# The narrowing of block 2 by seven products over both batches, with gated sums in the wide stages and weight sums by DMA

## What was changed

The narrowing of block 2 is made for both batches together, by seven products over the two halves of hidden units, the two batches and the two halves of 256 output columns. Each has 8 steps, and a step has six tiles of 128 tokens by 256 columns, in three passes. Products 5 and 4 run between the wide stages of batch 0 and batch 1; products 1, 2, 6, 7 and 3 run at the end. GpSimd forms sums of gated values in the wide stages and VectorE the last of them. The weight sums for both matrices of block 2 are made in DRAM by copying and accumulating DMAs that GpSimd issues during block 1, and are loaded like weights. The parts of products 5 and 4 are stored in DRAM and read back; VectorE puts the parts together.

```diff
-WIDE_FIRST, OUT_FIRST = (8, 16, 24, 40), {2: 32, 3: 48}
-BLOCKS = 56
+WIDE_FIRST, OUT_FIRST = (8, 16, 24, 36), (32, 44)
+BLOCKS = 54
+OUT_ORDER = (5, 4, 1, 2, 6, 7, 3)
+OUT_STEPS, OUT_EARLY = 7 * STEPS, 2 * STEPS
+OUT_AHEAD = 3
+EARLY_RING, LATE_RING = 4, 5
...
+        kept = nc.dram_tensor("kept", (2, 3, P, 2 * QUAD), F32, kind="Internal").ap()
+        w_sum = nc.dram_tensor("w_sum", (5, 2, STEPS, P, QUAD), F32, kind="Internal").ap()
...
         # SyncE: loads
+            if n == WIDE_FIRST[2]:
+                sp.wait_ge(s_added, 48)
...
         # GpSimd
+            def copy_sums(into, source):
+                nc.gpsimd.dma_start(w_sum[into], source).then_inc(s_copied, 16)
+
+            def add_sums(k, into, source):
+                pool.wait_ge(s_copied, 16 * (k + 2))
+                nc.gpsimd.dma_start(w_sum[into], source, accum_op=ALU.add, max_dma_last_dim=8192).then_inc(s_added, 16)
+
+            def first_gated_sum(f):
+                pool.wait_ge(s_gate, gated(2 * STEPS + f, 12))
+                nc.gpsimd.tensor_tensor(pair[0][f][:], pair[0][f][:], pair[0][F1T + f][:], ALU.add).then_inc(s_gsum, 1)
+
+            def next_gated_sums(f):
+                pool.wait_ge(s_gate, gated(3 * STEPS + f, 12))
+                pool.wait_ge(s_glo, OUT_STEP0 + OUT_BEGIN[5] + f + 1)
+                nc.gpsimd.tensor_tensor(pair[0][f][:], pair[0][f][:], pair[1][f][:], ALU.subtract).then_inc(s_gsum, 1)
+                pool.wait_ge(s_glo, OUT_STEP0 + OUT_BEGIN[4] + f + 1)
+                pool.wait_ge(s_gsum, STEPS + 2 * f + 1)
+                nc.gpsimd.tensor_tensor(pair[0][F1T + f][:], pair[0][F1T + f][:], pair[0][f][:], ALU.subtract).then_inc(s_gsum, 1)
...
+                    if q == 0 and f == 0:
+                        copy_sums(slice(0, 2), wq[1:3])
+                        copy_sums(4, wq[0])
...
+                    if q == 0 and f == 6:
+                        add_sums(0, slice(0, 2), wq[0:2])
+                    if q == 1 and f == 1:
+                        pool.wait_ge(s_added, 32)
+                        copy_sums(3, w_sum[2])
+                    if q == 1 and f == 5:
+                        add_sums(2, 3, wq[3])
...
+                    if q == 0 and i == 3:
+                        pool.wait_ge(s_added, 16)
+                        copy_sums(2, w_sum[0])
+                    if q == 0 and i == 11:
+                        add_sums(1, 2, wq[2])
...
         # ScalarE: the high part of a step's gated values, 768 tokens at once
+                nc.scalar.copy(o_hi[out_set(i)][:], factor_pair(i)[:]).then_inc(s_ghi, 1)
...
         # VectorE: the low part, and the putting together
+            def gated_low(i):
+                dve.wait_ge(s_ghi, OUT_STEP0 + i + 1)
+                nc.vector.tensor_tensor(o_lo[out_set(i)][:], factor_pair(i)[:], o_hi[out_set(i)][:].bitcast(F32),
+                                        ALU.subtract).then_inc(s_glo, 1)
...
         # TensorE
-            def out_tile(q, c, f, i):
-                d = hidden_set(q, c, f)
-                par = (OUT_FIRST[q] + f // 2) % 2
-                cols, half = slice(i * P, (i + 1) * P), halves[f % 2]
-                return three_passes(ps[:, DOWN_BANKS[q][c][i], :], g_hi[d][:, cols], g_lo[d][:, cols],
-                                    b_hi[par][:, half], b_lo[par][:, half], f == 0, f == F2T - 1)
+            def out_tile(i, t):
+                f, d, par = i % STEPS, out_set(i), out_block(i) % 2
+                bank = OUT_BANKS[OUT_ORDER[i // STEPS]][t // 2]
+                rows, cols = slice(t * P, (t + 1) * P), slice(i % 4 * QUAD, (i % 4 + 1) * QUAD)
+                return three_passes(ps[:, bank, t % 2 * QUAD:(t % 2 + 1) * QUAD], o_hi[d][:, rows], o_lo[d][:, rows],
+                                    b_hi[par][:, cols], b_lo[par][:, cols], f == 0 and t % 2 == 0, f == STEPS - 1, True)
...
+                for i in range(OUT_EARLY) if q == 2 else range(OUT_EARLY, OUT_STEPS - 2):
+                    out_step(i)
```

More of the change, by code:

```diff
@@ L125 @@
 MIXES = 16
+LATE = 2 * STEPS
+OUT_ORDER = (5, 4, 1, 2, 6, 7, 3)
+OUT_STEPS, OUT_EARLY = 7 * STEPS, 2 * STEPS
+OUT_AHEAD = 3
+EARLY_RING, LATE_RING = 4, 5
+EARLY_MIXES = 11
+OUT_BEGIN = {k: STEPS * i for i, k in enumerate(OUT_ORDER)}
 def block_of(n):
@@ L175, in down_order @@
 def down_order(q):
[L177 to L180, removed]
+    return ([(c, f) for c in range(2) for f in range(2)] + [(c, f) for f in range(2, F1T - 2) for c in range(2)]
+            + [(c, f) for c in range(2) for f in range(F1T - 2, F1T)])
 def down_step(q, c, f):
-    return (2 * F1T * q if q < 2 else 4 * F1T + 2 * F2T * (q - 2)) + down_order(q).index((c, f))
+    return 2 * F1T * q + down_order(q).index((c, f))
+OUT_STEP0 = 4 * F1T
 def hidden_set(q, c, f):
@@ new lines, in program @@
+        early_at = [gate_at + pair_size * i if i < 12 else w_fold_at + pair_size * (i - 12) for i in range(F2T)]
+        x_at = [base + 4 * (i * KT * TOK + k * TOK) for i in range(2) for k in range(KT)]
+        t_early = [rest_at + pair_size * i for i in range(6)]
+        late_at = ([mix_at] + t_early[:3] + [x_at[0]] + x_at[2:5] + [mix_at + pair_size] + t_early[3:] + [x_at[1]] + x_at[5:])
+        pair = [[sb(f"pair{q}{i}", [P, S], at=at[i]) for i in range(F2T)] for q, at in enumerate((early_at, late_at))]
@@ new lines, in program @@
+        o_hi = [sb(f"o_hi{i}", [P, S], F32R, at=at[0]) for i, at in enumerate(o_at)]
+        o_lo = [sb(f"o_lo{i}", [P, S], F32R, at=at[1]) for i, at in enumerate(o_at)]
+        tile_size = 4 * 2 * QUAD
+        u2 = [sb(f"u2_{i}", [P, 2 * QUAD], at=s_set[1] + tile_size * i) for i in range(3)]
+        u6 = [sb(f"u6_{i}", [P, 2 * QUAD], at=s_set[1] + tile_size * (3 + i)) for i in range(3)]
+        u4 = [sb(f"u4_{i}", [P, 2 * QUAD], at=probs_at + 4 * pair_size + tile_size * i) for i in range(3)]
@@ L317, in program @@
-        out_sb = [sb(f"out_sb{i}", [P, DM], at=out_at[i]) for i in range(5)]
+        assert spare_at + pair_size <= w_fold_at and s_set[1] + 6 * tile_size <= s_set[0]
+        assert s_set[0] + 2 * pair_size + tile_size <= s_set[0] + 8 * BLK and len(late_at) == F2T
+        assert part_at[2] + 2 * tile_size <= ops_at + 3 * ops_size - 8 * BLK and 2 * pair_size <= 4 * half_size
+        kept = nc.dram_tensor("kept", (2, 3, P, 2 * QUAD), F32, kind="Internal").ap()
+        w_sum = nc.dram_tensor("w_sum", (5, 2, STEPS, P, QUAD), F32, kind="Internal").ap()
@@ L636, in block_low_next @@
                 pool.wait_ge(s_hi[half], n + 1)
-                cols = A22 if half and block_of(n)[0] == "wide" else halves[half]
+                cols = A22 if half and WIDE_FIRST[0] <= n < WIDE_FIRST[2] else halves[half]
                 nc.gpsimd.tensor_tensor(b_lo[n % 2][:, cols], stage[n % 2][:, cols], b_hi[n % 2][:, cols].bitcast(F32),
@@ L662, in prepare @@
             def prepare(n):
-                if block_of(n)[0] == "wide":
+                if n < WIDE_FIRST[2]:
                     weight_sums(n)
@@ L757, in _ @@
+                    if q == 3 and f:
+                        next_gated_sums(f - 1)
+                if q == 2:
+                    for i in range(OUT_EARLY):
+                        if i % 4 in (0, 2):
+                            block_low_next(following(out_block(i)), i % 4 // 2)
+                        if i == 1:
+                            first_gated_sum(STEPS - 1)
+                        mix_parts(3, "out", i)
+                if q >= 2:
+                    continue
                 order = down_order(q)
@@ L758, in _ @@
                 for i, (c, f) in enumerate(order):
[L759 to L779, removed]
+                    if i + LEAD < len(order):
+                        fold_low(q, *order[i + LEAD])
@@ L781, in _ @@
+            next_gated_sums(STEPS - 1)
+            for i in range(OUT_EARLY, OUT_STEPS):
+                n = following(out_block(i))
+                if i % 4 in (0, 2) and n:
+                    block_low_next(n, i % 4 // 2)
         @block.scalar
@@ L997, in send, with gated_high @@
-            def send(q, c, i):
-                o = 6 * (q - 2) + 3 * c + i
-                act.wait_ge(s_out_sb, o + 1 - (o == 11))
-                first = q % 2 * S + c * HALF + i * P
-                act.dma_start(out[first:first + P, :], out_sb[o % 5][:]).then_inc(s_out[o % 5], 16)
+                    nc.scalar.copy(x_hi[:, x_tile(q, k, c)], ps[:, DOWN_BANKS[c][k], 0:HALF]).then_inc(s_xhi, 1)
+            def gated_high(i):
+                last = 3 * STEPS - 1 if i < OUT_EARLY else 4 * STEPS - 1
+                at = i % OUT_EARLY if i < OUT_EARLY else i - OUT_EARLY
+                ring = EARLY_RING if i < OUT_EARLY else LATE_RING
+                if i == 0:
+                    act.wait_ge(s_down, OUT_STEP0)
+                if at == 1:
+                    act.wait_ge(s_sum_lo, sums_ready(last - 1))
+                if at == 2:
+                    act.wait_ge(s_prod, product(last - 1, 7))
+                if 3 <= at < 3 + ring:
```

(158 more changed lines are left out.)

354 lines of the change are left out of this document (187 added, 167 removed).

## The program it belongs to

```python
# attention: 2 batches x 8 heads, 768 tokens, 64 wide; masked by cluster, softmax, times v
x = attn_out.transpose(0, 2, 1, 3).reshape(1536, 512)
# block 1
h = (x @ w1) * (x @ w2) @ w3            # 512 -> 1024, gate, 1024 -> 1024
x = h @ w_out                           # 1024 -> 512
# block 2
h = x @ w_in                            # 512 -> 2048
g = h * clip(h + 3.0, 0.0, 6.0) / 6.0
return g @ w_out2                       # 2048 -> 512: the narrowing
```

## Baseline

| | us |
|---|---|
| time, median of 3 (714.17 to 714.26) | 714.2 |
| span of the profiled execution | 712.1 |
| PE busy | 704.0 (99%) |
| DVE busy | 495.6 (70%) |
| ACT busy | 391.9 (55%) |
| POOL busy | 445.6 (63%) |
| PE's share of the chain that ended last | 95% |
| main DMA queue | 64.81 MB, 31.9% of 16 engines' span |

### One profiled run, no edit

One profiled execution on the slowest core, in us unless ns is written; L12 is line 12 of the kernel. 1 busy time (PEld: TensorE's weight loads), 2 busy tenths in 40 slices (PEclk: granted clock), 3 DMA queues, 4 the chain that ended last, 5 costly groups with the idle time before them and its releaser, 6 DMA issues.

```text
span 712.1 us, 11835 instructions
## 1 busy us (share of the span) xinstructions
PE 704.0 (99%) x4019; PEld 606.4 (85%) x4019; DVE 495.6 (70%) x754; ACT 391.9 (55%) x808; POOL 445.6 (63%) x455
## 2 busy tenths in 40 slices
PE   8999999999999999999999999999999999999998
PEld 6787667676777767999999999999988889998886
DVE  6238787887878786677986779888865548874221
ACT  6316565665656675454454445477754447775333
POOL 5954553453353474996969969788557768853221
PEclk9999999999999999999999999999999999999999
DMA  8647755665665503121002110012212233221202
GB/s 294 188 106 209 186 121 133 164 156 143 164 157 124 110 13 82 60 78 43 15 16 89 61 60 1 31 61 87 75 48 71 75 103 120 74 76 60 72 32 90
DMA packets 41772, 68.50 MB, mean 96 GB/s; under 512 B 10224, under 2 KB 17904, under 8 KB 41712
## 3 DMA queue, kind: packets, MB, share of 16 engines
q1 hardware_dynamic: 36048, 64.81, 31.9%
q10 hardware_dynamic: 5664, 2.93, 1.4%
HBM read 44.07 MB, written 3.19 MB: 66 GB/s over the span
## 4 chain that ended last, share of the span: by engine, by line
PE 95%; DVE 2%; DMA 1%; ACT 1%; issue 1%; SPq 0%
PE ps L1381 21%; PE ps L1383 21%; PE ps L1382 21%; PE ps L1507 9%; PE ps L1493 9%; PE ps L1481 5%; PE ps L1483 4%; PE ps L1450 1%; DMA wo_raw<-in_wo 1%; DVE neg_max L1163 1%; DVE g_lo L1299 1%; PE ps L1467 0%; PE ps L1415 0%; ACT probs L803 0%; PE ps L1421 0%
## 5 line engine op out<-in xcount | busy, mean ns | idle before, releaser
L638 POOL TENSOR_TENSOR b_lo<-stage,b_hi 128x512 fp32r<-128x512 f32 x94 | 111.3, 1185 | 101.9 <-ACT b_hi L886 101.7
L1299 DVE TENSOR_TENSOR g_lo<-gate,g_hi 128x384 fp32r<-128x384 f32 x96 | 83.7, 879 | 64.9 <-ACT g_hi L975 64.8
L1163 DVE TENSOR_REDUCE neg_max<-ps 128x1 f32<-128x768 f32 x96 | 91.2, 952 | 24.2 <-PE ps L1483 24.0
L803 ACT ACTIVATE probs<-ps,neg_max 128x768 f32<-128x768 f32 x96 | 86.7, 903 | 31.5 <-DVE neg_max L1163 30.8
L975 ACT CAST g_hi<-gate 128x384 fp32r<-128x384 f32 x96 | 49.2, 514 | 90.4 <-PE ps L1383 90.4
L1493 PEld LDWEIGHTS ps<-ident,probs 128*128 128x128 f32 x576 | 65.2, 140 | 17.7 <-issue 8.3
L1493 PE MATMUL ps<-ident,probs 128*128 128x128 f32 x576 | 78.1, 277 | 0.0
L1184 DVE TENSOR_TENSOR sum_lo<-sum_raw,sum_hi 128x768 fp32r<-128x768 f32 x64 | 65.5, 1026 | 14.4 <-ACT sum_hi L862 14.1
L595 POOL TENSOR_TENSOR x_lo<-x_raw,x_hi 128x384 fp32r<-128x384 f32 x15 | 15.3, 1018 | 95.8 <-PE ps L1493 70.0
L1224 DVE COPY probs_t<-ps 128x512 f32<-128x512 f32 x96 | 64.0, 682 | 16.1 <-PE ps L1493 15.7
L1383 PE MATMUL ps<-b_hi,g_lo 128*128 128x512 f32 x192 | 74.8, 390 | 0.0
(11 more groups left out here) (129 smaller groups left out, 1846.1 us busy)
## 6 DMA issues: line engine op xcount, KB each, us to landing
stage<-in_wio SPq DMA_DIRECT2D x64, 256.0 KB, 2.6
qk_ops<-qk_split SPq DMA_DIRECT2D x32, 384.0 KB, 5.6
stage<-in_w SPq DMA_DIRECT2D x46, 256.0 KB, 3.1
qk_raw<-in_qk SPq DMA_DIRECT2D x16, 384.0 KB, 4.9
qk_ops<-qk_split SPq DMA_DIRECT2D x32, 192.0 KB, 5.2
v_raw<-in_v SPq DMA_DIRECT2D x16, 192.0 KB, 2.6
recip_all<-recip_rows SPq DMA_DIRECT2D x32, 96.0 KB, 3.0
out<-out_sb ACTq DMA_DIRECT2D x11, 256.0 KB, 2.2
```

The costliest lines, as they stand in the source:

```text
L638: nc.gpsimd.tensor_tensor(b_lo[n % 2][:, cols], stage[n % 2][:, cols], b_hi[n % 2][:, cols].bitcast(F32), ALU.subtract).then_inc(s_lo[half ...
L803: nc.scalar.activation(probs[g % PROBS][:].rearrange("p (a b) -> p a b", a=2), scores[g % 2], ACT.Exp, bias=neg_max[:, g:g + 1], scale=1.0 ...
L1163: nc.vector.tensor_reduce(neg_max[:, g:g + 1], scores[g % 2], AX.XY, ALU.max, negate=True).then_inc(s_max, 1)
L1299: nc.vector.tensor_tensor(g_lo[i][:], hidden(q, c, f)[0][:], g_hi[i][:].bitcast(F32), ALU.subtract).then_inc(s_glo, 1)
```

## Expected

Where the change acts, TensorE was taken as the bound, so matmul spacings were summed: 714.2 - 9.6 + 1.5 (1 us for weight DMAs, 0.5 for GpSimd's load) gives about 706 us; predicted 706.0, range 703.0 to 713.5.

## Measured

New time over old: 1.0591, so slower.

| | before, us | after, us |
|---|---|---|
| time, median | 714.2 | 756.6 (754.4 to 759.4) |
| span of the profiled execution | 712.1 | 757.6 |
| PE busy | 704.0 | 709.0 |
| DVE busy | 495.6 | 565.8 |
| POOL busy | 445.6 | 456.4 |

The ratio is 1.0591 (95% interval 1.0558 to 1.0623): the kernel is 5.9% slower. Busy TensorE hardly grew; 94% of the span is now busy instead of 99%. The profiled execution after is the longest of its four (759.4 us), so sums of its stages come out some 3 us above differences of medians. From the page after: the engines, then the granted clock in 40 slices, and the queues.

A forecast was written before the change was run, and what follows sets the result against it.

The forecast's parts named there:

- TensorE's gain of 9.6 us: Block 2's narrowing: 1,008 matmuls of 256 columns, 0.120 us apart, take 121.0 us in place of 130.6.
- I allow 1 us: Block 1: allowance for GpSimd's first 4 MB weight sum, with some 22 us until GpSimd waits for it, and late weights.
- strongest way to the other side: Block 1: GpSimd waits for or issues its DMAs, weights arrive late; some 12 us, ending about 717 us; chance of slower 0.17.
- It just keeps up; I allow 0.5 us: Block 2's last wide stage: GpSimd's work with gated sums takes 6.7 to 7.5 us of a 7.3 us step; 0.5 us allowed.
- The tail: End of the kernel: one drain and one store stay, with no change in time.

## Afterwards

### Why the prediction was wrong

The forecast was 706.0 us in a range of 703.0 to 713.5; measured were 756.6. The main cause of the 42.4 us is what the change hangs on GpSimd: its weight DMAs cost 29.1 us and its gated sums 21.0 us, against a gain of some 10 us on TensorE. With both taken out the kernel took 706.5 us. So the number of the forecast is that of a kernel without the two loads that it priced at 1 and 0.5 us.

- **TensorE's gain of 9.6 us** (1,008 matmuls of 256 columns at 0.120 us in place of 576 of 512 columns at 0.2267 us) was right in mechanism and size. After the change ten of them start in 1.20 us, and with weight DMAs and gated sums taken out the two parts of the narrowing take 125.2 us where they took 135.1. As the change stands they take 133.1 us, since 8 us are given back, in waits for VectorE and GpSimd above all.
- **"I allow 1 us" for the weight DMAs and late weights** is the step that failed worst: they cost 29.1 us. The forecast asked only whether the sum would be ready for GpSimd. That part was near: the accumulating DMA of 4 MB took 25.4 us and GpSimd waited 2.9 us. It did not ask who else loads meanwhile. Of 6 MB of copies begun at 276.3 us the last landed 23 us later, and all that SyncE asked for in that time took some 20 us instead of 3. The last reciprocals of attention were among it; TensorE stood for 16.3 us and then ran at a granted clock of 0.50, which is 1.2 GHz: matmuls of 384 columns start 0.32 us apart instead of 0.17 until 307 us, which costs another 2.4 us. The stage grew by 18.7 us. With the copies issued one wide step later the kernel took 749.3 us: the reciprocals came in time, and the next weights were late instead (a stop of 8.0 us). With each DMA shrunk to 8 KB it took 732.2 us. So of the 29.1 us the bytes make 24.4 and the issuing 4.7. The forecast's strongest way to the other side had named GpSimd's waiting, its issuing and late weights in block 1, at 12 us in all; neither the late reciprocals nor the hold on VectorE were in it.
- **That issuing costs VectorE time** stood nowhere in the forecast. After GpSimd issues a DMA, a VectorE operation with two SBUF inputs waits until GpSimd's unbroken run of instructions ends: 11.29 us for one of 256 columns that takes 0.41 us elsewhere. Three others of the changed kernel took 4.07, 4.79 and 5.06 us. Six copies of 8 KB added to the kernel before, which moved next to nothing, cost 7.6 us and showed four such operations, of 7.34, 3.40, 4.77 and 4.19 us. Bytes can lengthen a hold: in the changed kernel GpSimd first waited 2.9 us for a landing and then had ten instructions to make up, where with the small copies it had six, and the narrowing around them took 47.5 us against 42.0. The Trainium skill, "SBUF — State Buffer", section "SBUF: two separate sides", states that VectorE and GpSimd take a shared pair of ports by an exclusive lock held for a whole instruction. The trace agrees that VectorE stands while GpSimd works, but here the hold outlasts single instructions: ten of GpSimd's passed, none longer than 1.3 us. That it is this lock which is kept is not shown.
- **"It just keeps up; I allow 0.5 us"** for GpSimd's gated sums was the other step that failed: they cost 21.0 us. The durations were near (2 to 2.4 us forecast, 1.85 and 2.12 us measured in the last wide stage), and so was the load of a step (6.7 to 7.5 us forecast; with two lower halves at 1.63 us it is 7.2). The forecast weighed GpSimd's time and not what it does to VectorE, which is fuller in these stages and on whose gates and low parts TensorE's banks depend. With the sums VectorE's gates of 384 columns take 1.08 us in place of 0.88 and its low parts of 768 columns 1.74 in place of 1.02, and the wide stages 64 us in place of 56 to 59. TensorE's clock adds to it: after three of the stops that follow, of 1.9 to 3.1 us from matmul to matmul, it was 0.50 for 3.4 us each. With each sum replaced by three fills, together no shorter than it, the kernel took 712.9 us, and the clock stayed full: 14.6 us of the 21.0 go with the sums' reading, and 6.4 us are left for GpSimd's own time, of which TensorE's waits for late lower halves of weights show 3.3. The fills are also shorter one by one (0.74 us); as VectorE's operations show no stretch at all beside them, that is not likely to matter, but no fill as long as a sum was run. The same section of the Trainium skill says that a VectorE operation with two SBUF inputs contends only with a GpSimd operation that reads SBUF; the fills agree, with 0.83 us a gate.
- **The tail** stayed, as forecast: 3.4 us from the end of TensorE's work to the end of the span, 3.1 before.

The medians add up: 714.2 before; 706.5 with narrowing in seven products but neither weight DMAs nor real gated sums (9.9 us won in the narrowing, 2.2 us lost in block 2's first wide stage); 21.0 for gated sums, 4.7 for issuing DMAs, 24.4 for their bytes: 756.6 us. That the small loads queue behind the size of the copies' packets is read from the traces: in the bursts one packet of 1.5 KB stands to one of 64 KB, which takes 3 us or more, and a load of 256 KB landed 9.2 us after its issue beside a copy in packets of 64 KB, but in 3.4 us beside the accumulating DMA in packets of 8 KB. The latter also moved fewer bytes per us (4 MB in 25.4 us against 6 MB in 23), and a run that changes the size of the packets alone was not made.

### What to carry to other kernels

Before work is moved to an engine with idle time, ask what else stands still while it works: add what it does to the lengths of the neighbour's operations (here VectorE's gates went from 0.88 to 1.08 us), not only its own time. A bulk DMA beside a tuned pipeline needs more than a deadline of its own: list each load that falls in its window, with the wait behind it, and start it where nothing small is urgent, or, which no run here tried by itself, cut it in small packets. GpSimd's DMAs belong just before a pause of GpSimd (behind two such issues no VectorE operation was held), not before a run of its instructions.

### What the runs showed of the hardware

- After GpSimd issued a DMA, of 8 KB as of 2 MB, a VectorE operation with two SBUF inputs waited until GpSimd paused or issued its next DMA: 11.29, 4.07, 4.79 and 5.06 us in the changed kernel, and 7.34, 3.40, 4.77 and 4.19 us in the kernel before with small copies. Where GpSimd paused for 1 us right behind the issue, nothing was held.
- While 6.29 MB went through GpSimd's queue in 23 us, in packets of 64 KB, loads of 96 and 256 KB from SyncE's queue took 20.4 and 20.1 us to land instead of 2.9 and 3.0. Beside 4 MB in packets of 8 KB a load of 256 KB took 3.4 us.
- After stops of TensorE of 16.3 and 9.4 us the granted clock was 0.50, after the first until 307.0 us, 5.3 us from the restart; after three stops of 1.9 to 3.1 us in the kernel without weight DMAs it was 0.50 for 3.4 us each. With fills, a stop of 2.2 us was followed by no such stretch.
- GpSimd's fills of 768 columns (0.74 us each) left VectorE's operations at their lengths; its additions of two SBUF tiles stretched them by 0.2 to 0.7 us each on average.
- Matmuls of 512, 384 and 256 moving columns, each with a load of 128 x 128 weights, start 0.2267, 0.1733 and 0.120 us apart at full clock: each 128 columns cost 0.0533 us, one cycle of 2.4 GHz a column, and 13 ns are left over for all three.
